# An attention and mixture-of-experts kernel: a new order of work in its attention part

## The chip, the core and the metric

The kernel runs on one core of a Trainium2 chip. Its five engines are TensorE (PE), VectorE (DVE), ScalarE (ACT), GpSimd (POOL) and SyncE (SP, which here only starts DMAs). The metric is the time of one execution on the device in microseconds.

## What is computed

Linear attention over 8 batches of 8 heads, 576 positions and 64 values a head, then two mixture-of-experts layers over the 4608 rows of 512 that come out. All inputs are float32.

```python
def _attn_ref(q, k, v):
    q_s = np.exp(q - np.max(q, axis=-1, keepdims=True))
    q_s = q_s / (np.sum(q_s, axis=-1, keepdims=True) + 1e-09)
    k_s = np.exp(k - np.max(k, axis=2, keepdims=True))
    k_s = k_s / (np.sum(k_s, axis=2, keepdims=True) + 1e-09)
    kv = np.einsum('bhsd,bhse->bhde', k_s, v)
    return np.einsum('bhsd,bhde->bhse', q_s, kv)
# x = attention output as rows [4608, 512]
# layer 1: rows with x @ w_skip > 0 go to expert argmax(x @ w_gate):
#          out = x + gate * (relu(x @ w1[e]) @ w2[e])
# layer 2: expert argmax of normalised x @ normalised embeddings / tau:
#          out = gate * (relu(x @ w1[e]) @ w2[e])
```

## The kernel before

**Stages.** The attention part makes the rows, routes them and scatters them to DRAM, sorted by expert (`rows`). Two expert stages follow, one for each layer. Each loops over experts and tiles of 128 rows. Order on an engine is the order of its program. Between engines only semaphores order the work. Every helper ends in `then_inc` of its semaphore and begins with `wait_ge` of what it needs.

**Supersteps.** The attention part runs in four supersteps (`SUP`, n from 0 to 3). Each handles two batches, 2n and 2n+1, as nine tiles (`G`, j from 0 to 8) of 128 positions by 512 values. Tiles 0 to 3 hold batch 2n, tiles 5 to 8 batch 2n+1, and tile 4 holds 64 positions of each.

**Keys of a batch b.** VectorE takes the maximum over positions: `k_fold` (L641), `k_partial` (L647, L648). TensorE transposes it into PSUM (`k_max_T`, L466), VectorE reduces it (`k_columns`, L658), TensorE spreads it over the partitions (`k_max_rows`, L475), and VectorE subtracts it from the keys (`k_subtract`, L668, L670, semaphore `ksub`). ScalarE takes the exponential (`exp_k`, L396, L398), TensorE multiplies by the values (`kv`, L492, in a first piece of three head pairs and a last of one), and VectorE divides by the sums (`kv_normal`, L689 to L693, semaphore `kvn`). The key steps use PSUM bank 6, which `kv` uses too (with a part of bank 7). Only batch 1 has its key steps in bank 0.

**Queries of a tile.** VectorE takes the maxima of both batches (`q_max`, L679, in two halves by heads, one semaphore count at the end), GpSimd subtracts them (`subtract_qmax`, L327), TensorE transposes (`q_T`, L506), ScalarE takes the exponential (`q_part`, L418, for tile 4 L415 and L416).

**Outputs of a tile.** TensorE multiplies by `kvn` (`mm`, L526), VectorE divides (`x_out`, L705 to L707) into x, TensorE transposes x (`x_T`, L536), ScalarE copies the transpose and squares x (`x_part`, L425, L427), TensorE makes the router's logits (`logits`, L549).

**Routing of a superstep.** VectorE makes norms from the squares (`norms`, L69 to L79 and L715 to L717), picks experts (`choose`, L723 to L741), TensorE counts (`ranks`, L561 to L567), VectorE computes positions (`place`, up to L767, semaphore `idx`), and GpSimd scatters nine tiles (L361). `choose` and `place` of superstep n run inside superstep n+1, and those of the last one behind it, followed by `sequence`, which makes the expert stage's tables.

**First weights.** The expert matmuls use weights split in a high part (rounded) and a low part (the rest), each in four pieces of 2048 columns. For the first expert GpSimd makes both parts of pieces 0 and 1 in eight strips (`split0`, L369, L371) at the end of the attention part, ahead of its last scatter. For pieces 2 and 3 ScalarE makes the high parts (L1144) and VectorE the low ones (L1375), both at the start of the expert stage.

**Loads.** All loads of keys, queries and values stand in SyncE's queue: keys of batch 0, queries of superstep 0, keys of batch 1, values of superstep 0, and for each later superstep two keys, queries, values, each behind a wait for the buffer.

## Time and profile before

| | us |
|---|---|
| median of three runs | 1198.61 |
| range of the runs | 1193.7 to 1199.18 |
| profiled execution, its time | 1197.08 |
| its span in the trace | 1195.3 |
| busy in the span: PE, DVE, ACT, POOL | 1047.2, 600.7, 418.8, 214.2 |
| mean granted TensorE clock | 0.956 |

The expert stages run from the first expert matmul (L1171) to the end, and TensorE is full there. The attention part comes before it. For that part a share of busy time says little, since the engines wait for one another in turn. It is read from the timeline, tile by tile, and from windows of one superstep each.

### The profile page before, as it was taken

To read this page: it belongs to the slowest core of one execution; us is meant where nothing else is said; L and a number is where in the kernel's file an instruction comes from. 1 tells how busy PE (TensorE), PEld (TensorE's weight loads), DVE (VectorE), ACT (ScalarE), POOL (GpSimd) and SP (SyncE) were. 2 spreads that over 40 slices of the span, in tenths; PEclk is the share of its full clock that TensorE was granted. 3 is DMA by queue.
4 is the path that set the end of the run, shared out by engine and by line. 5 is a ranking of instruction groups with operands and counts; after the bars stand their busy time and mean duration, and the time that the engine had idled before them with its cause. 6 is when DMAs were issued, how large, how long until landed. Compare 5 with 4: busy or idle time off the path is not lost.

```text
span 1195.3 us, 25244 instructions
## 1 busy us (share of the span) xinstructions
PE 1047.2 (88%) x5790; PEld 898.5 (75%) x5791; DVE 600.7 (50%) x1668; ACT 418.8 (35%) x733; POOL 214.2 (18%) x322
## 2 busy tenths in 40 slices
PE   1777778734997999999999949999999999999997
PEld 0677768723886888888888837888888888888886
DVE  7566575461656857585655564222525252225432
ACT  1233334331435444443533314223324242224421
POOL 3230524373001102010010000100101011001110
PEclk9989988966998999999999979999999999999999
DMA  9775750206625515243331013421525252214540
GB/s 228 213 245 156 226 166 19 80 38 240 201 66 180 198 50 210 70 152 108 114 128 62 35 63 133 149 70 62 192 83 179 85 171 106 70 62 153 182 146 29
DMA packets 109934, 153.03 MB, mean 128 GB/s; under 512 B 53127, under 2 KB 69511, under 8 KB 109904
## 3 DMA queue, kind: packets, MB, share of 16 engines
q1 hardware_dynamic: 86304, 72.01, 20.0%
q0 software_dynamic: 22384, 80.62, 18.9%
q8 instruction: 14, 0.23, 0.1%
q10 hardware_dynamic: 1216, 0.04, 0.1%
q14 instruction: 16, 0.13, 0.0%
HBM read 122.86 MB, written 30.83 MB: 129 GB/s over the span
## 4 chain that ended last, share of the span: by engine, by line
PE 81%; DVE 9%; issue 4%; ACT 2%; DMA 2%; POOL 1%; DVEq 0%; POOLq 0%; SPq 0%; ACTq 0%
PE ps L1171 31%; PE ps L1189 30%; PE ps L1201 5%; PE ps L526 3%; PE ps L492 3%; PE ps L1164 2%; PE ps L1218 2%; PE ps L506 1%; PE ps L1210 1%; DVE qmax L679 1%; ACT sq L427 1%; PE ps L536 1%; DVE kpart L647 1%; POOL rows L361 1%; DVE kpart L648 1%
## 5 line engine op out<-in xcount | busy, mean ns | idle before, releaser
L1189 PE MATMUL ps<-wts,hs 128*128 x1608 | 402.7, 400 | 1.6 <-DVE outb L1304 1.6
L1171 PE MATMUL ps<-wts,xs 128*128 x1608 | 382.9, 395 | 12.7 <-DVE wts L1277 7.3
L1171 PEld LDWEIGHTS ps<-wts,xs 128*128 128x128 f32 x1608 | 306.5, 191 | 78.3 <-issue 14.4
L1189 PEld LDWEIGHTS ps<-wts,hs 128*128 128x128 f32 x1608 | 292.6, 189 | 59.9 <-issue 2.5
L1282 DVE TENSOR_TENSOR xs<-ps,xs 128x512 fp32r<-128x512 f32 x69 | 47.7, 691 | 233.7 <-ACT xs L1089 233.7
L1127 ACT ACTIVATE hr<-ps 128x512 f32<-128x512 f32 x134 | 80.0, 597 | 229.5 <-PE ps L1171 225.5
L1096 ACT CAST hs<-ps 128x512 fp32r<-128x512 f32 x134 | 77.7, 582 | 212.8 <-PE ps L1189 145.9
L1288 DVE TENSOR_TENSOR hs<-ps,hs 128x512 fp32r<-128x512 f32 x134 | 91.9, 687 | 115.0 <-ACT hs L1096 109.8
L246 POOL DMA_DIRECT2D stage<-in_w x52 | 39.1, 753 | 388.9 <-DVE wts L1277 372.5
L1277 DVE TENSOR_TENSOR wts<-stage,wts 128x2048 f32 x48 | 107.5, 2284 | 0.0
L1082 ACT CAST wts<-stage 128x2048 f32 x48 | 89.1, 1906 | 0.5 <-issue 0.2
L1027 POOL DMA_INDIRECT out<-outb,idx x38 | 37.9, 998 | 224.8 <-DVE outb L1304 149.9
L1201 PE MATMUL ps<-ident,hr 128*128 128x128 f32 x536 | 69.5, 273 | 0.0
L1164 PE MATMUL ps<-ident,xa 128*128 128x128 f32 x276 | 42.3, 277 | 30.4 <-DMA xa<-rows 30.4
L1022 POOL DMA_INDIRECT rows<-outb,idx x29 | 31.0, 1068 | 193.0 <-DVEq L1353 153.2
L1201 PEld LDWEIGHTS ps<-ident,hr 128*128 128x128 f32 x536 | 61.6, 141 | 5.0 <-issue 0.2
L1164 PEld LDWEIGHTS ps<-ident,xa 128*128 128x128 f32 x276 | 34.5, 142 | 39.3 <-DMA xa<-rows 21.8
L425 ACT COPY xT<-ps 128x512 f32<-128x512 f32 x36 | 21.1, 585 | 116.1 <-PE ps L536 116.1
L361 POOL DMA_INDIRECT rows<-xb,idxA x36 | 38.0, 1056 | 108.9 <-DVE idxA L767 99.1
L327 POOL TENSOR_TENSOR qs<-qb,qmax 128x512 f32<-128x512 f32 x36 | 44.5, 1268 | 61.2 <-DVE qmax L679 58.8
L506 PE MATMUL ps<-ident,qs 128*128 128x128 f32 x144 | 25.5, 306 | 29.2 <-ACT eqT L418 18.6
L1089 ACT CAST xs<-ps 128x512 fp32r<-128x512 f32 x69 | 40.1, 581 | 31.2 <-PE ps L1164 31.2
(198 smaller groups left out, 1017.2 us busy)
## 6 DMA issues: line engine op xcount, KB each, us to landing
stage<-in_w POOLq DMA_DIRECT2D x52, 1024.0 KB, 7.3
xa<-rows SPq DMA_DIRECT2D x69, 256.0 KB, 2.7
xring<-rows SPq DMA_DIRECT2D x67, 258.0 KB, 2.9
vaug<-in_v SPq DMA_DIRECT2D x72, 128.0 KB
kb<-in_k SPq DMA_DIRECT2D x8, 1024.0 KB, 5.8
qb<-in_q SPq DMA_DIRECT2D x8, 1024.0 KB, 8.1
stage<-in_w SPq DMA_DIRECT2D x4, 1024.0 KB, 9.4
rows<-padrow SPq DMA_DIRECT2D x14, 258.0 KB, 4.2
```

Source lines behind the costliest of these rows:

```text
L327: pool.tensor_tensor(qs[:, j, :, :], qb[:, :, j, :], qmax[:, :, j:j + 1].to_broadcast([P, H, DH]), ALU.subtract).then_inc(s["qsub"], 1)
L361: pool.indirect_dma_start(rows, bass.IndirectOffsetOnAxis(ap=idxA[:, n % 2, j:j + 1], axis=0), xb[:, n % 2, j, :], None, bounds_check=last ...
L1082: nc.scalar.copy(chunk_of(0, x + 1, c), stage[:, c * WCH:(c + 1) * WCH]).then_inc(w_hi[c], 1)
L1096: nc.scalar.copy(hs[:, 0, 4 * half:4 * half + 4, :], ps[:, 3 + half, :].rearrange("p (c t) -> p c t", t=P)).then_inc(z["hs_hi"], 1)
L1127: nc.scalar.activation(hr[:, half * 512:(half + 1) * 512], ps[:, 1 + half, :], ACT.Relu).then_inc(z["relu"], 1)
L1164: i = nc.tensor.transpose(ps[:, 0, c * P:(c + 1) * P], xa[:, c * P:(c + 1) * P], ident[:, :])
L1171: i = nc.tensor.matmul(ps[:, 1 + half, :], xs[:, a, c, :], wts[:, bass.ds(x & 1, 1), w, c * F + half * 512:c * F + half * 512 + 512].rearr ...
L1189: i = nc.tensor.matmul(ps[:, 5, :], hs[:, a, c, :], wts[:, bass.ds(x & 1, 1), w, KC * F + c * D:KC * F + (c + 1) * D].rearrange("p o n -> ...
L1201: i = nc.tensor.transpose(ps[:, 3 + half, (c % 4) * P:(c % 4 + 1) * P], hr[:, c * P:(c + 1) * P], ident[:, :])
L1277: dve.tensor_tensor(chunk_of(1, x + 1, c), stage[:, c * WCH:(c + 1) * WCH], chunk_of(0, x + 1, c).bitcast(F32), ALU.subtract).then_inc(w_l ...
L1282: dve.tensor_tensor(xs[:, 1, :, :], ps[:, 0, :].rearrange("p (c t) -> p c t", t=P), xs[:, 0, :, :].bitcast(F32), ALU.subtract).then_inc(z[ ...
L1288: dve.tensor_tensor(hs[:, 1, cs, :], ps[:, 3 + half, :].rearrange("p (c t) -> p c t", t=P), hs[:, 0, cs, :].bitcast(F32), ALU.subtract).th ...
```

## The change

**ScalarE.** In the loop over tiles the exponential of tile j+1 now stands ahead of tile j-1's `x_part`, and in `x_part` the square stands ahead of the copy. The square waits for VectorE's output (`xev`). The ring of copies `xT` has four places instead of three.

**Opening.** Loads come as keys, queries, values of batch 0, then keys, queries, values of batch 1. `q_max` is split by tiles (0 to 4, 5 to 8), and each part signals. `kv(0)` needs only batch 0, and batch 1's key steps move into superstep 0, to bank 6. The embeddings' norm moves ahead of `k_subtract(0)`.

**Key steps.** On TensorE and VectorE the key steps of the next two batches stand one to three tiles later, and each `x_out` has at most one of them in front. `kv` of the odd batch moves from tile 0 to tile 1.

**First weights.** `split0` is gone. ScalarE makes the high parts of all four pieces in tiles 4 to 7 of superstep 3, VectorE the low parts of pieces 0 and 1 behind outputs 5 and 6. The low parts of pieces 2 and 3 stay at the start of the expert stage.

```diff
@@ loads, SyncE
-            load_q(0)
-            load_k(1)
-            load_v(0)
+            load_q(0, 0)
+            load_v(0, 0)
+            load_k(1)
+            load_q(0, 1)
+            load_v(0, 1)
@@ GpSimd
-                if j == 0:
-                    pool.wait_ge(s["qmax"], n + 1)
+                if j in (0, 5):
+                    pool.wait_ge(s["qmax"], 2 * n + 1 + j // 5)
...
-            for c in range(2):
-                pool.wait_ge(w_first[c], 16)
-            pool.wait_ge(s["ksub"], B)
-            pool.wait_ge(s["qsub"], G * SUP)
-            for i in range(KC * F // SPAN):
-                split0(i)
@@ ScalarE
-                act.wait_ge(s["tx"], g + 1)
-                if g >= 3:
-                    act.wait_ge(s["lg"], g - 2)
-                nc.scalar.copy(xT[:, g % 3, :, :], ps[:, 5, :].rearrange("p (c t) -> p c t", t=P)).then_inc(s["xT"], 1)
+                act.wait_ge(s["xev"], g + 1)
                 act.wait_ge(s["ssq"], g)
                 nc.scalar.activation(sq[:, :], xb[:, n % 2, j, 0:D], ACT.Square,
                                      accum_out=ssq[:, n % 2, j:j + 1]).then_inc(s["ssq"], 1)
+                act.wait_ge(s["tx"], g + 1)
+                if g >= 4:
+                    act.wait_ge(s["lg"], g - 3)
+                nc.scalar.copy(xT[:, g % 4, :, :], ps[:, 5, :].rearrange("p (c t) -> p c t", t=P)).then_inc(s["xT"], 1)
+
+            def first_high(c):
+                act.wait_ge(w_first[c], 16)
+                act.wait_ge(s["qsub"], G * SUP)
+                act.wait_ge(s["kv"], B)
+                nc.scalar.copy(wts[:, 0, 0, c * WCH:(c + 1) * WCH], stage[:, c * WCH:(c + 1) * WCH]).then_inc(w_hi[c], 1)
...
-                    x_part(n, j - 1)
-                    if j == 3 and not last:
-                        exp_k(2 * n + 2)
                     if j < G - 1:
                         q_part(n, j + 1)
-                if not last:
-                    q_part(n + 1, 0)
+                    elif not last:
+                        q_part(n + 1, 0)
+                    x_part(n, j - 1)
+                    if j == 1 and n > 0:
+                        exp_logits(n - 1)
+                    if j == 3 and n == 0:
+                        exp_k(1)
+                    if j == (6 if n == 0 else 4) and not last:
+                        exp_k(2 * n + 2)
+                    if j >= 4 and j < 4 + NCH and last:
+                        first_high(j - 4)
@@ TensorE
-                    pe.wait_ge(s["ksub"], min(b + 2 - b % 2, B))
+                    pe.wait_ge(s["ksub"], 1 if b == 0 else b + 2 - b % 2)
                     pe.wait_ge(s["ek"], b + 1)
-                    pe.wait_ge(s["v_in"], 16 * (2 + 2 * H) * (b // 2 + 1))
+                    pe.wait_ge(s[f"v_in{b % 2}"], (16 * H if b % 2 else 16 * (2 + H)) * (b // 2 + 1))
...
+                    if j == 1 and not first:
+                        kv(2 * n + 1, (0, 1, 2))
+                        kv(2 * n + 1, (3,))
+                    if j == 7 and not last:
+                        k_max_T(nxt + 1)
+                    if j == 8 and not last:
+                        k_max_rows(nxt + 1)
@@ VectorE
-                heads = slice(4 * part, 4 * part + 4)
...
+                js = slice(0, 5) if part == 0 else slice(5, G)
+                dve.wait_ge(s[f"q_in{part}"], (48, 16)[part] * (n + 1))
+                dve.tensor_reduce(qmax[:, :, js], qb[:, :, js, :], AX, ALU.max).then_inc(s["qmax"], 1)
+
+            def first_low(c):
+                dve.wait_ge(w_hi[c], 1)
+                dve.tensor_tensor(wts[:, 0, 1, c * WCH:(c + 1) * WCH], stage[:, c * WCH:(c + 1) * WCH],
+                                  wts[:, 0, 0, c * WCH:(c + 1) * WCH].bitcast(F32), ALU.subtract).then_inc(w_lo[c], 1)
```

ScalarE, superstep 1, around tiles 1 to 4, before (eqT: exponentials of a query tile; xT: copy of the transposed x; sq: square; ek: exponentials of keys):

```order
L427 ACTIVATE sq,ssq<-xb 128x512
L418 ACTIVATE eqT<-ps 128x512
L425 COPY xT<-ps 128x512
L427 ACTIVATE sq,ssq<-xb 128x512
L396 ACTIVATE ek<-ek 128x2048
L398 ACTIVATE ek<-ek 64x512
L415 ACTIVATE eqTm<-ps 128x4x64
L416 ACTIVATE eqTm<-ps 128x4x64
```

The same stretch now, where the lines of `q_part` are L403 to L406, of `x_part` L412 and L417 and of `exp_k` L384 and L386:

```order
L406 ACTIVATE eqT<-ps 128x512
L412 ACTIVATE sq,ssq<-xb 128x512
L417 COPY xT<-ps 128x512
L403 ACTIVATE eqTm<-ps 128x4x64
L404 ACTIVATE eqTm<-ps 128x4x64
L412 ACTIVATE sq,ssq<-xb 128x512
L417 COPY xT<-ps 128x512
L406 ACTIVATE eqT<-ps 128x512
```

The exponentials moved ahead of square and copy, and the key exponentials left this stretch for tile 4.

TensorE, end of superstep 0, before (kmax: spreading a batch's key maxima; kvn: outputs; vaug: keys times values):

```order
L475 MATMUL ps<-ident,kmax 128x128 x4
L506 MATMUL ps<-ident,qs 128x128 x4
L526 MATMUL ps<-kvn,eqT 128x130 x4
L536 MATMUL ps<-ident,xb 128x128 x4
L549 MATMUL ps<-router,xT 128x17 x4
L506 MATMUL ps<-ident,qs 128x128 x4
L526 MATMUL ps<-kvn,eqT 128x130 x4
L536 MATMUL ps<-ident,xb 128x128 x4
L549 MATMUL ps<-router,xT 128x17 x4
L492 MATMUL ps<-vaug,ek 128x130 x15
```

The same place now (L462 and L471 are the key maxima, L502 the queries, L520 the outputs, L530 and L543 x and logits, L488 keys times values):

```order
L462 MATMUL ps<-ident,kpart 128x128 x4
L530 MATMUL ps<-ident,xb 128x128 x4
L543 MATMUL ps<-router,xT 128x17 x4
L502 MATMUL ps<-ident,qs 128x128 x4
L520 MATMUL ps<-kvn,eqT 128x130 x4
L471 MATMUL ps<-ident,kmax 128x128 x4
L530 MATMUL ps<-ident,xb 128x128 x4
L543 MATMUL ps<-router,xT 128x17 x4
L488 MATMUL ps<-vaug,ek 128x130 x15
```

The spreading of the last key maxima moved behind the last outputs, two rows ahead of the next key-value sums.

VectorE, the opening from the first `k_columns` on, before:

```order
L658 TENSOR_REDUCE kmax<-ps 128x4
L668 TENSOR_TENSOR ek<-kb,ps 128x8x4x64
L670 TENSOR_TENSOR ek<-kb,ps 64x512
L679 TENSOR_REDUCE qmax<-qb 128x36 x2
L69 TENSOR_SCALAR ess<-ess 8x1
```

and now, from the end of the embeddings' norm on:

```order
L771 TENSOR_SCALAR xb<-xb,ess 8x512
L773 RECIPROCAL invtau<-taub 128x1
L665 TENSOR_TENSOR ek<-kb,ps 128x8x4x64
L667 TENSOR_TENSOR ek<-kb,ps 64x512
L673 TENSOR_REDUCE qmax<-qb 128x8x5
L782 COPY router<-ps 128x4x8
L686 TENSOR_SCALAR ksum<-ps 128x4
L687 RECIPROCAL ksum<-ksum 128x4
L690 TENSOR_TENSOR kvn<-ps,ksum 64x4x64 x2
L641 TENSOR_TENSOR t<-kb 128x1024
```

The embeddings moved ahead of the subtraction, and batch 1's fold (L641) behind the first division by the key sums.

## Rows read from the trace of the kernel before

**Rows 1.** Windows: length, busy (x) of PE PEld DVE ACT POOL, clock, DMA, GB/s.

```profile
0.00:45.77 45.77, 14.13 (x68) 11.93 (x70) 27.59 (x44) 8.18 (x10) 16.95 (x124) 1.00 0.92 238
45.77:99.45 53.68, 40.69 (x321) 39.28 (x321) 33.42 (x70) 20.23 (x41) 11.04 (x9) 0.90 0.75 229
99.45:153.87 54.42, 40.71 (x338) 39.43 (x338) 37.67 (x90) 20.57 (x42) 19.94 (x18) 0.94 0.59 175
153.87:211.24 57.37, 44.28 (x338) 43.21 (x338) 37.80 (x90) 20.57 (x42) 19.80 (x18) 0.85 0.30 83
211.24:248.73 37.49, 29.84 (x272) 29.12 (x272) 15.38 (x54) 14.64 (x36) 19.14 (x19) 1.00 0.17 65
```

**Rows 2.** Timeline, superstep 3, tiles 6 and 7: start, us, engine, line.

```profile
237.28 1.06 PE L526 MATMUL ps<-kvn,eqT 128*128 128x130 f32 x8
...
238.61 0.96 PE L549 MATMUL ps<-router,xT 128*128 128x17 f32 x8
238.81 0.58 ACT L425 COPY xT<-ps 128x512 f32<-128x512 f32 x1 [2.14 <-PE ps L536]
...
239.29 0.63 ACT L427 ACTIVATE sq<-xb 128x512 bf16<-128x512 f32 x1
...
239.91 0.59 ACT L418 ACTIVATE eqT<-ps 128x512 f32<-128x512 f32 x1
...
240.65 0.63 PE L506 MATMUL ps<-ident,qs 128*128 128x128 f32 x4 [1.07 <-ACT eqT L418]
...
241.11 1.06 PE L526 MATMUL ps<-kvn,eqT 128*128 128x130 f32 x8
```

**Rows 3.** Timeline, end of superstep 1 and start of 2.

```profile
143.98 3.60 PE L492 MATMUL ps<-vaug,ek 128*128 128x130 f32 x30
...
149.29 0.17 DVE L69 TENSOR_SCALAR half<-ssq 128x9 f32<-128x9 f32 x1 [5.23 <-ACT sq L427]
...
149.60 1.36 PE L492 MATMUL ps<-vaug,ek 128*128 128x130 f32 x10
...
152.55 0.16 DVE L689 TENSOR_SCALAR ksum<-ps 128x4 f32<-128x4 f32 x1
...
153.87 1.16 PE L526 MATMUL ps<-kvn,eqT 128*128 128x130 f32 x8 [2.47 <-DVE kvn L693]
```

**Rows 4.** Timeline, VectorE, one output of superstep 3.

```profile
238.37 0.17 DVE L705 TENSOR_SCALAR rsum<-ps 128x8 f32<-128x8 f32 x1 [2.71 <-PE ps L526]
...
238.57 0.20 DVE L706 RECIPROCAL rsum<-rsum 128x8 f32<-128x8 f32 x1
...
238.81 0.69 DVE L707 TENSOR_TENSOR xb<-ps,rsum 128x512 f32<-128x512 f32 x1
```

**Rows 5.** Timeline, the opening.

```profile
17.00 5.01 DVE L679 TENSOR_REDUCE qmax<-qb 128x36 f32<-128x2304 f32 x2
...
26.47 1.19 DVE L641 TENSOR_TENSOR t<-kb 128x1024 f32<-128x1024 f32 x1
...
36.75 7.62 PE L492 MATMUL ps<-vaug,ek 128*128 128x130 f32 x40 [3.08 <-DVE ek L670]
```

**Rows 6.** Groups by line and shape up to 284 us: busy, mean ns.

```profile
L396 ACT ACTIVATE ek<-ek 128x2048 f32<-128x2048 f32 x8 | 15.2, 1904 | 21.7 <-DVE ek L670 21.7
...
L398 ACT ACTIVATE ek<-ek 64x512 f32<-64x512 f32 x8 | 5.0, 620 | 0.0
```

**Rows 7.** Timeline, TensorE behind its longest wait of superstep 1.

```profile
121.60 1.08 PE L506 MATMUL ps<-ident,qs 128*128 128x128 f32 x4 [3.74 <-ACT eqTm L416]
```

**Rows 8.** Timeline, from the last norms to the first expert matmul.

```profile
248.73 1.04 DVE L69 TENSOR_SCALAR half<-ssq 128x9 f32<-128x9 f32 x1 [1.99 <-ACT sq L427]
...
257.98 0.23 DVE L723 COPY lg<-ps 128x72 f32<-128x72 f32 x1
...
263.12 0.17 DVE L767 CAST idxA<-posf 128x9 uint32<-128x9 f32 x1 [0.17 <-DVE posf L763]
...
285.92 8.52 PE L1171 MATMUL ps<-wts,xs 128*128 x24 [1.69 <-DVE xs L1282]
```

More of the change, by code:

```diff
@@ L47 @@
 SQRT_SEED = 532487669
-SPAN = 512
 class Steps:
@@ L236, in program @@
         w_first = [sem(f"w_first{c}") for c in range(NCH)]
+        w_hi = [sem(f"w_hi{c}") for c in range(NCH)]
+        w_lo = [sem(f"w_lo{c}") for c in range(NCH)]
         def w_load(eng, ex, c, arrived):
@@ L328, in subtract_qmax @@
                                    ALU.subtract).then_inc(s["qsub"], 1)
-            for j in range(G):
+            for j in range(5):
                 subtract_qmax(0, j)
@@ L352, in attention_gpsimd @@
             pool.nop().then_inc(s["tables"], 1)
+            for j in range(5, G):
+                subtract_qmax(0, j)
             last_row = pool.to_reg(NR * CAP - 1)
@@ L787, in attention_vector @@
                             ).then_inc(s["router"], 1)
-            for n in range(SUP):
+            kv_normal(0)
+            k_fold(1)
+            x_out(0, 0)
+            k_partial(1)
+            x_out(0, 1)
+            k_columns(1)
+            x_out(0, 2)
+            k_subtract(1)
+            q_max(0, 1)
+            dve.wait_ge(s["tables"], 1)
+            st.then(dve.tensor_copy(tok[:, :], toki[:, :]))
+            st.then(dve.tensor_scalar(tok[64:P, 4:5], tok[64:P, 4:5], float(S - 64), None, ALU.add))
+            x_out(0, 3)
+            k_fold(2)
+            kv_normal(1)
+            k_partial(2)
+            x_out(0, 4)
+            k_columns(2)
+            x_out(0, 5)
+            k_subtract(2)
+            q_max(1, 0)
+            x_out(0, 6)
+            k_fold(3)
+            k_partial(3)
+            x_out(0, 7)
+            k_columns(3)
+            x_out(0, 8)
+            q_max(1, 1)
+            k_subtract(3)
+            norms(0)
+            for n in range(1, SUP):
                 last = n == SUP - 1
@@ L1051, in gpsimd_part @@
                     pool.wait_ge(z["xa"], 16)
-                    for c in range(2):
-                        w_load(pool, pool.snap(second, min_val=0, max_val=2 * E - 1), c, w_in)
-                    for c in (2, 3):
+                    for c in range(NCH):
                         pool.wait_ge(w_lo[c], 1)
```

208 lines of the change are left out of this document (88 added, 120 removed).

## The prediction

> **What bounds the kernel now.** I read first the split of the span [rows 1], cut at the first group of output matmuls of each superstep (45.77, 99.45, 153.87, 211.24), at the start of the last norms (248.73) and at the first expert matmul (285.92). The attention part is everything before 285.92. The rest, 909.4 of the 1195.3 us, runs code that the change touches only in the split of the first expert's weights. In the attention part no engine is full: in the superstep from 99.45, TensorE is busy 40.7 and VectorE 37.7 of 54.4 us, ScalarE 20.6. It is a ring of waits, and the reader should find it in one tile's turn [rows 2]. TensorE does outputs (L526) at 237.28, x transposes and logits to 239.57; ScalarE copies x (238.81), squares it (239.29) and only then takes the exponential of the next tile (239.91 to 240.50); TensorE's next query transposes (L506) stand waiting for that until 240.65, and the outputs follow at 241.11. The turn is 3.83 us. TensorE's own part is 2.29 (237.28 to 239.57) and 0.46 (240.65 to 241.11), 2.75 in all. So about 1.08 us of every turn is ScalarE's order, not its load: its three operations need 1.69 of 3.83.
>
> Then the seams of the supersteps [rows 3]: from 143.98 TensorE sums keys times values, transposes and makes logits until 150.96, while the norms run on VectorE from 149.29 to 152.55; VectorE's division of the key-value sums follows, and outputs start at 153.87 after a 2.47 us wait.
>
> **ScalarE's order.** The exponential of tile j+1 now stands ahead of tile j-1's square and copy. Its input (L506) is ready while TensorE is still at outputs and x transposes, so it costs ScalarE nothing and TensorE stops waiting: the turn falls from 3.83 towards 2.75, where nothing else is late. The square now waits for VectorE's output, not for TensorE's transpose; it stands ahead of the copy, and what is queued behind it is the copy, hence the transposes of the next tile. VectorE's three instructions of a tile take 1.13 us (238.37 to 239.50 [rows 4]), well inside 2.75. What is late next differs by stage.
>
> **Supersteps 1 and 2.** They carry the key steps for the next two batches, and VectorE is next: 37.7 us busy in 54.4 [rows 1]. Its work does not change. On top of it come the gaps between instructions that wait for one another: 238.37 plus 0.17 to 238.57 is 0.03 [rows 4], over 90 instructions (x90) some 3 us; the wait for the first outputs, 1.1; and the seam. There the change adds a wait: the last key transposes (kbc of batch 2n+3) move from tile 6 to tile 8, and they share PSUM bank 6 with the key-value sums, so the sums now stand behind VectorE's last key subtraction. Behind that subtraction TensorE has 6.9 us of sums, transposes and logits (143.98 to 150.96 [rows 3]), while VectorE has output 1.2, ScalarE's square 0.8 (0.63 and the read of its sum), norms 3.3: VectorE pauses 0.8 and about 1.7. Add 1 for key columns and rows that come late from TensorE. The sum is 37.7 + 3 + 1.1 + 2.5 + 1 = 45.3; I take 46, since a hand walk forgets pauses. The bounds are 41 (VectorE's work and gaps alone) and 54.4 (nothing gained). TensorE fits: nine turns of 2.75, two key-value groups of 5 and key steps and ranks of 3.5 are some 38. Superstep 1 gains 54.4 - 46 = 8.4. Superstep 2 took 57.4 with a mean granted clock of 0.85, against 0.94 in superstep 1 [rows 1]; with fewer and shorter waits I let that go too, and it gains 11.4.
>
> **Opening and superstep 0.** Now: subtraction of batch 0 ends at 17.00, maxima of both query batches to 22.0, embeddings until 26.47, then the whole key chain of batch 1 (26.47 to 36.7), and only then the first key-value sums, 7.62 us, and outputs at 45.77 [rows 1, 5]. In the changed order the embeddings (4.5, of which 1.2 lie under TensorE's transposes) stand ahead of the subtraction, which ends at 17.0 + 3.3 = 20.3; exponentials 1.9 and 0.6 [rows 6] give 22.9, sums 7.6 give 30.5, division 1.3 and a start give outputs at 33. Values of batch 0 are loaded before keys of batch 1; k0, q0 and v0 are 3.8 MB, at the 238 GB/s of [rows 1] 16 us plus the first microseconds, under 22.9. So outputs start 12.8 us earlier.
> Most of that is owed back inside superstep 0, because batch 1's key chain moved there. VectorE's work there is 33.4 [rows 1] plus fold, maxima, columns and subtraction of one batch, 6.3 (10.3 in the opening less TensorE's 2.5 and 1.5 lost beside GpSimd), plus 2.3 of query maxima: 42. Gaps 3. Then it waits: outputs 0 and 2, 2.3; the sums of batch 1, which themselves wait for the subtraction and ScalarE's exponential, 2.4; column transposes of batch 2, which stand behind three tiles of logits, 3.8, and its rows, 1.5; and then TensorE waits some 8 us for the maxima of batch 3, which stand behind a subtraction and a query maximum. That gives TensorE a slow clock [rows 7] and VectorE a wait of 4 for outputs 8, and the seam costs 4 more. Sum 63: superstep 1 starts at 96 instead of 99.45. I take a gain of 3.5. Ends: 0 (all owed back) and 9.5 (no slow clock, TensorE's wait half as long).
>
> **Superstep 3** has no key steps: 37.5 from first outputs to norms [rows 1]. Eight turns could each drop 1.08, but ScalarE now also writes the high parts of the first weights, four pieces of the size of L396 (1.9 [rows 6]) in turns 4 to 7: 1.69 + 1.9 = 3.6 a turn, so these four gain only 0.2. 4 x 1.08 + 4 x 0.2 = 5.1: 32.4. VectorE's two low parts, 2.3 each, lie between outputs and fit in turns of 3.6.
>
> **The tail.** With GpSimd's split in progress the norms took 9.25 us (248.73 to 257.98 [rows 8]); without it they took 3.26 (149.29 to 152.55 [rows 3]). The split is gone from GpSimd: 6.0 less, of which I keep 5.6, since the last logits may now end the wait. What follows (choice, places, scatter, loads, first expert matmul at 285.92, 22.8 after the indices at 263.12) stays; the low parts of the second weight half still stand there on VectorE.
>
> **The sum.** 3.5 + 8.4 + 11.4 + 5.1 + 5.6 = 34.0. The profiled execution took 1197.1 (span 1195.3), so 1163. The median of the runs, 1198.6, lies 1.5 above it; the runs reach from 1193.7 to 1199.2, and I leave the forecast at 1163.
>
> **Rivals.**
> (1) GpSimd against the norms. Query maxima come in two parts, and GpSimd's last four query subtractions now end about where norms start in supersteps 1 and 2 (it first issues nine scatters). If they overlap, norms grow by up to 6.0, of which the seam's 1.7 us of slack hides some: 4 each, some more elsewhere beside folds. Two or three times: 10 less gained, 1173.
> The Trainium skill has the rule, in "SBUF — State Buffer", "Who interferes with whom": VectorE's instructions with two SBUF inputs or in a two-port mode and GpSimd's shut each other out for whole instructions; the trace agrees, 9.25 against 3.26 us for the same instructions.
> (2) VectorE alone bounds supersteps 1 and 2 (41 to 43), superstep 0 gains 9: 1150 to 1153. For it: nothing on VectorE is added. Against it: two seams with real waits.
> (3) The turn does not shorten in the supersteps with key steps, because ScalarE meets the key exponentials (2.5 us, in turn 4) before the next tile's exponential and VectorE's chain of steps keeps its old pace. Then only superstep 3, the tail and the opening gain: 14, so 1183.
> (4) Slower. After a wait of 3.74 us the four query transposes took 1.08 instead of 0.6 us [rows 7], so TensorE ran at 1.2 and not 2.4 GHz. The new waits (8 us in superstep 0, two at each seam) could leave it at 1.2 GHz for most of supersteps 0 to 2. Its work there at 2.4 GHz is some 38 us each; at 1.2 the periods would become 76 instead of 54. The gain of 34 is used up once TensorE spends some 70 us more than before at 1.2 GHz on work that is late (half of it is loss), and at 90 us the time is 1208. Against it: the share of TensorE's work in a superstep rises from 38/54 to 38/46, and superstep 0 alone has a wait longer than now.
> The Trainium skill, "TensorE: Matmul & The Clock Gate", "HAM oscillation — how this bites in real kernels", says that loops whose matmul groups are parted by waits are thrown back to the slow clock in every round. By it rival 4 would be the likely one; by the rows the clock is 0.94 in a superstep with four such waits.
> (5) Little changes: SyncE's one queue now has two maxima loads and two value loads in a row, each behind a wait; if batch data came 10 us late in three supersteps the gain would fall under 6. Against it: the DMA share is 0.59 and 0.30 in supersteps 1 and 2 [rows 1].
>
> **How the numbers follow.** Forecast case 1163 (within 1156 to 1170) 0.48; rival 1 0.17; rival 2 0.17; rival 3 0.10; rival 4 0.04; rival 5 0.04. The ends of the unknown costs: supersteps 0 to 2 at 0, 4.4 and 7.4 give 1175; at 9.5, 12 and 15 they give 1150. The range 1149 to 1179 leaves out most of rival 3, and 4 and 5. A measurement tells about 0.5%, 6 us, from no change: faster 0.92, same 0.04, slower 0.04.
>
> **What would show it.** Turns of 2.75 to 3 us between output groups in the first half of superstep 3, 3.6 in its second; periods of 46 in supersteps 1 and 2 with the wait before L506 on the exponential gone and VectorE over 80% busy; outputs from 33; superstep 0 of 63 with a long TensorE wait on the key maxima late in it; norms of 3.3 at the end, with idle GpSimd; first expert matmul near 252, and 909 us behind it as before. I am wrong if the periods stay above 50, if norms take over 4 us, if the time before 33 is set by a load, or if the part behind the first expert matmul changes.

## The result

| | before | after |
|---|---|---|
| median of four runs each, us | 1197.93 | 1159.26 |
| range of the runs | 1193.7 to 1199.18 | 1156.18 to 1164.83 |
| profiled execution, its span | 1195.3 | 1154.6 |

The ratio over the runs is 0.9688, with a 95% interval of 0.964 to 0.9737: 3.1% faster. The forecast was 1163 us.

**Windows of after**, cut as in [rows 1] at the first outputs of each superstep and at the last norms (length, busy (x) of PE PEld DVE ACT POOL, clock, DMA, GB/s):

```profile
0.00:28.93 28.93, 10.25 (x61) 9.22 (x62) 15.93 (x38) 5.05 (x7) 9.22 (x101) 1.00 1.04 230
28.93:95.20 66.27, 46.72 (x331) 45.51 (x329) 42.63 (x76) 24.22 (x44) 17.55 (x34) 0.82 0.86 236
95.20:139.36 44.16, 40.39 (x339) 39.40 (x339) 35.76 (x89) 21.52 (x42) 18.44 (x18) 0.92 0.78 213
139.36:183.66 44.30, 40.41 (x338) 39.39 (x338) 35.76 (x89) 21.52 (x42) 18.63 (x18) 0.92 0.47 131
183.66:213.45 29.79, 27.94 (x260) 27.44 (x260) 19.44 (x56) 21.22 (x39) 12.55 (x9) 1.00 0.21 81
```

The opening (0 to 28.93) is 16.8 us shorter than before's 45.77, superstep 0 is 12.6 longer than 53.68. Supersteps 1 and 2 fell from 54.42 and 57.37 to 44.16 and 44.30, superstep 3 from 37.49 to 29.79. TensorE's busy time in superstep 1 hardly moved (40.7 and 40.4): its waits went.

**One turn in superstep 3**, timeline of after (start, us, engine, line), the place of [rows 2]:

```profile
203.63 1.06 PE L520 MATMUL ps<-kvn,eqT 128*128 128x130 f32 x8
...
204.84 0.59 ACT L406 ACTIVATE eqT<-ps 128x512 f32<-128x512 f32 x1
...
205.78 0.63 PE L502 MATMUL ps<-ident,qs 128*128 128x128 f32 x4
...
205.94 0.58 ACT L417 COPY xT<-ps 128x512 f32<-128x512 f32 x1
...
206.25 1.06 PE L520 MATMUL ps<-kvn,eqT 128*128 128x130 f32 x8
```

Outputs follow outputs after 2.62 us (203.63 to 206.25). The exponential of the next tile runs at 204.84, under TensorE's logits, and the query transposes that need its bank start at 205.78 straight behind the logits. No line of TensorE has a wait. ScalarE's copy (205.94) now comes last, when TensorE is already at the next tile.

**The seam**, end of superstep 1 in after, the place of [rows 3]:

```profile
136.58 1.36 PE L488 MATMUL ps<-vaug,ek 128*128 128x130 f32 x10
...
138.03 0.16 DVE L686 TENSOR_SCALAR ksum<-ps 128x4 f32<-128x4 f32 x1 [3.63 <-PE ps L488]
...
139.36 1.16 PE L520 MATMUL ps<-kvn,eqT 128*128 128x130 f32 x8 [0.98 <-DVE kvn L690]
```

The outputs of superstep 2 wait 0.98 us for the division of the key-value sums, where they waited 2.47.

**The opening** of after, the place of [rows 5]:

```profile
15.28 2.25 DVE L665 TENSOR_TENSOR ek<-kb,ps 128x2048 f32<-128x2048 f32 x1
...
20.70 6.55 PE L488 MATMUL ps<-vaug,ek 128*128 128x130 f32 x40 [4.77 <-ACT ek L386]
...
28.93 1.06 PE L520 MATMUL ps<-kvn,eqT 128*128 128x130 f32 x8
```

The first key-value sums start at 20.70 instead of 36.75, behind ScalarE's exponentials, and no longer behind batch 1's key steps.

**The tail** of after, the place of [rows 8]:

```profile
213.45 0.17 DVE L68 TENSOR_SCALAR half<-ssq 128x9 f32<-128x9 f32 x1 [2.23 <-ACT sq L412]
...
216.71 0.23 DVE L720 COPY lg<-ps 128x72 f32<-128x72 f32 x1
...
221.85 0.17 DVE L764 CAST idxA<-posf 128x9 uint32<-128x9 f32 x1 [0.16 <-DVE posf L760]
...
245.10 5.18 PE L1187 MATMUL ps<-wts,xs 128*128 x12 [1.89 <-DVE xs L1298]
```

Norms take 3.26 us (213.45 to 216.71) where they took 9.25, and the indices are there 8.40 us after the start of the norms, not 14.39.

The account, from the same marks in both traces, against the prediction's terms:

| stretch | before | after | gain | predicted |
|---|---|---|---|---|
| opening and superstep 0 | 99.45 | 95.20 | 4.25 | 3.5 |
| superstep 1 | 54.42 | 44.16 | 10.26 | 8.4 |
| superstep 2 | 57.37 | 44.30 | 13.07 | 11.4 |
| superstep 3 to norms | 37.49 | 29.79 | 7.70 | 5.1 |
| norms to indices | 14.39 | 8.40 | 5.99 | 5.6 |
| indices to first expert matmul | 22.80 | 23.25 | -0.45 | 0 |
| expert stages | 909.38 | 909.50 | -0.12 | 0 |
| sum | 1195.3 | 1154.6 | 40.7 | 34.0 |

### The profile page after: what moved, and what is told of

Same layout as the page of the kernel before. It is cut to its first block, busy times and chain, and to the rows that moved or that the text cites. A ratio compares the mean times of both kernels' runs of the same rounds, so it can differ in the third digit from the quotient of the medians.

```text
span 1154.6 us, 25349 instructions
## 1 busy us (share of the span) xinstructions
PE 1043.9 (90%) x5790; PEld 897.1 (78%) x5791; DVE 594.9 (52%) x1670; ACT 425.0 (37%) x735; POOL 195.9 (17%) x305
## 3 DMA queue, kind: packets, MB, share of 16 engines
q1 hardware_dynamic: 86304, 72.01, 21.7%
## 4 chain that ended last, share of the span: by engine, by line
PE 84%; DVE 7%; issue 4%; DMA 2%; ACT 1%; POOL 1%; DVEq 0%; POOLq 0%; SPq 0%; ACTq 0%
PE ps L1187 32%; PE ps L1205 31%; PE ps L1217 5%; PE ps L488 4%; PE ps L1180 3%; PE ps L520 2%; PE ps L543 2%; PE ps L1234 2%; PE ps L1226 1%; PE ps L502 1%; PE ps L530 1%; DVE qmax L673 1%; POOL rows L366 1%; DVE ek L665 1%; DMA kb<-in_k 1%
## 5 line engine op out<-in xcount | busy, mean ns | idle before, releaser
L488 PE MATMUL ps<-vaug,ek 128*128 128x130 f32 x320 | 47.4, 317 | 15.8 <-DVE ek L667 6.9
L488 PEld LDWEIGHTS ps<-vaug,ek 128*128 128x128 f32 x320 | 45.7, 231 | 16.4 <-issue 9.1
L366 POOL DMA_INDIRECT rows<-xb,idxA x36 | 42.7, 1187 | 90.0 <-DVE idxA L764 80.3
L331 POOL TENSOR_TENSOR qs<-qb,qmax 128x512 f32<-128x512 f32 x36 | 39.7, 1138 | 57.8 <-DVE qmax L673 57.8
```

The source lines that it names most:

```text
L366: pool.indirect_dma_start(rows, bass.IndirectOffsetOnAxis(ap=idxA[:, n % 2, j:j + 1], axis=0), xb[:, n % 2, j, :], None, bounds_check=last ...
L488: i = nc.tensor.matmul(kv_ps[:, r, 0:2 * (DH + 1)], ek[:, slot, 2 * r:2 * r + 2, :].rearrange("p h d -> p (h d)"), vaug[:, g, 2 * r:2 * r ...
```

## Experiments

The question was which part of the change brings the gain, since four came together (ScalarE's order, the opening, the key steps' places, the first weights). Every kernel but e2 starts from the changed kernel or from one made of it. Nothing of the computation is left out in any. Ratios are against runs of before on the same chip: its medians were 1195.42 us beside e1 to e4, 1196.12 beside e5 to e8 and 1194.5 beside e9 and e10. The after of the result ran beside a before of 1197.93, so a difference of 2 or 3 us between its median and that of an experiment says little. e5 to e8 ran on one chip and can be compared among themselves. The lengths of the stretches, from marks taken in each trace as above (superstep 3 ends at the norms; us):

| kernel | first outputs | superstep 0 | 1 | 2 | 3 | norms to indices | to expert matmul |
|---|---|---|---|---|---|---|---|
| before | 45.77 | 53.68 | 54.42 | 57.37 | 37.49 | 14.39 | 22.80 |
| after | 28.93 | 66.27 | 44.16 | 44.30 | 29.79 | 8.40 | 23.25 |
| e1 | 29.33 | 77.20 | 55.85 | 54.01 | 41.32 | 8.40 | 22.95 |
| e2 | 45.92 | 46.06 | 45.64 | 46.76 | 31.28 | 17.32 | 22.67 |
| e3 | 28.71 | 66.05 | 44.15 | 44.31 | 27.82 | 18.80 | 22.82 |
| e4 | 29.97 | 63.29 | 44.15 | 44.31 | 29.78 | 8.39 | 22.82 |
| e5 | 44.01 | 47.79 | 45.81 | 47.58 | 29.79 | 8.40 | 23.03 |
| e6 | 28.92 | 63.06 | 46.62 | 42.14 | 31.01 | 8.68 | 23.37 |
| e7 | 44.60 | 44.79 | 42.94 | 46.76 | 29.78 | 8.40 | 23.20 |
| e8 | 28.83 | 67.53 | 44.85 | 47.45 | 31.17 | 8.41 | 22.92 |
| e9 | 30.33 | 72.84 | 54.33 | 57.50 | 39.66 | 8.40 | 22.70 |
| e10 | 45.27 | 44.99 | 42.94 | 43.48 | 29.01 | 8.86 | 22.77 |

### e1: everything but ScalarE's order

```diff
@@ x_part: copy ahead of square, as before
-                act.wait_ge(s["xev"], g + 1)
-                square
                 act.wait_ge(s["tx"], g + 1)
                 copy
+                square
@@ loop over tiles
+                    x_part(n, j - 1)
                     if j < G - 1:
                         q_part(n, j + 1)
                     elif not last:
                         q_part(n + 1, 0)
-                    x_part(n, j - 1)
```

> The changed kernel with ScalarE's old order in every tile turn: copy, square, then the exponential of the next tile; key steps, opening and first weights stay as changed. Theory (the ring through ScalarE set the turn, the new key steps alone only move work): turns of 3.8 us come back, supersteps 1 and 2 take about 52 us instead of 44.2, superstep 3 about 38 instead of 29.8 (its four turns with a weight piece become 3.8 + 1.9), superstep 0 about 70 instead of 66.3; 1159 grows by 28, to about 1187. Rival (the new place of the key steps made the gain in supersteps 1 and 2): these stay at 44 to 46, and only superstep 3 grows, to a total of about 1168.

Measured: 1201.99 us (1201.24 to 1203.62, 7 runs), ratio 1.0061 [1.0041, 1.0082]. The other three parts together make the kernel slower. That is the theory's direction by some 15 us more than it said, and the rival fell. Against before, e1's marks give: opening and superstep 0 7.1 us longer (106.53 against 99.45, with a clock of 0.76 in superstep 0 where before had 0.90), supersteps 1 and 2 together 1.9 shorter, superstep 3 3.8 longer, norms to indices 6.0 shorter. So most of the loss lies in the opening and superstep 0. TensorE in superstep 1 of e1, timeline:

```profile
118.04 1.06 PE L519 MATMUL ps<-kvn,eqT 128*128 128x130 f32 x8
...
121.41 0.63 PE L501 MATMUL ps<-ident,qs 128*128 128x128 f32 x4 [1.31 <-ACT eqT L406]
121.88 1.06 PE L519 MATMUL ps<-kvn,eqT 128*128 128x130 f32 x8
122.77 0.60 PE L461 MATMUL ps<-ident,kpart 128*128 128x128 f32 x4
...
125.75 0.63 PE L501 MATMUL ps<-ident,qs 128*128 128x128 f32 x4 [1.94 <-ACT eqTm L404]
126.21 2.02 PE L519 MATMUL ps<-kvn,eqTm 128*128 128x130 f32 x12
```

The wait of L501 on ScalarE's exponential is back (1.31 and 1.94 us here, 7.7 in six waits in this superstep), and where a key step (L461 at 122.77) stands between outputs and x transposes the turn is 4.33 us (121.88 to 126.21) instead of 3.84 (118.04 to 121.88): in this ring everything ahead of the x transposes delays ScalarE's copy, and so the exponential behind it. In these turns the key steps' new place is itself a cost under ScalarE's old order.

### e2: ScalarE's order alone, on the kernel before

```diff
-                    x_part(n, j - 1)
-                    if j == 3 and not last:
-                        exp_k(2 * n + 2)
                     if j < G - 1:
                         q_part(n, j + 1)
-                if not last:
-                    q_part(n + 1, 0)
+                    elif not last:
+                        q_part(n + 1, 0)
+                    x_part(n, j - 1)
+                    if j == 3 and not last:
+                        exp_k(2 * n + 2)
```

with the square ahead of the copy and four places in `xT`.

> The kernel before with ScalarE's new order alone (exponential first, square ahead of copy, four copies in the ring); key steps, opening, GpSimd's split of the first weights as before. Theory: superstep 3 falls from 37.5 to about 29, supersteps 0 to 2 from 53.7, 54.4 and 57.4 to about 49 each, the tail with slow norms stays at 14.4; together about 27 less, 1171. Rival (the key steps had to move first, since two of them in front of one output hold TensorE): supersteps 0 to 2 gain 2 us each at most, only superstep 3 gains 8; about 1185.

Measured: 1166.22 us (1166.12 to 1166.58), ratio 0.9767 [0.9732, 0.9802]: 29.2 us less than before on the same chip, of the 38.7 that the whole change brings. The rival fell; the theory's supersteps of 49 us came out as 46, and its total of 1171 as 1166. Windows of supersteps 0 and 1:

```profile
45.92:91.98 46.06, 38.70 (x320) 37.93 (x320) 33.32 (x70) 21.14 (x41) 11.03 (x9) 0.93 0.86 262
91.98:137.62 45.64, 39.98 (x338) 39.14 (x338) 36.19 (x90) 21.42 (x42) 19.01 (x18) 0.93 0.72 209
```

Superstep 1 starts at 91.98, 3.2 us earlier than in after, with the old opening still in place. Superstep 0 took 53.68 before and takes 46.06 by ScalarE's order alone. The tail grew from 14.39 to 17.32: the norms now come earlier, at 215.66, and GpSimd's split (until 228.5) covers more of what follows them.

### e3: first weights split by GpSimd again

```diff
+            for c in range(2):
+                pool.wait_ge(w_first[c], 16)
+            pool.wait_ge(s["ksub"], B)
+            pool.wait_ge(s["qsub"], G * SUP)
+            pool.wait_ge(s["kv"], B)
+            for i in range(KC * F // SPAN):
+                split0(i)
-                    if j >= 4 and j < 4 + NCH and last:
-                        first_high(j - 4)
-                    first_low(0)
-                    first_low(1)
```

> The changed kernel with the first weights' split as before: pieces 0 and 1 on GpSimd in eight strips behind the last query subtractions, pieces 2 and 3 on ScalarE and VectorE at the start of the expert stage. Theory (GpSimd's elementwise work holds up VectorE's norms): norms of 9 us instead of 3.3 at the end, so the indices come 6 us later or, where the split is not done by then, the last scatter waits for it; superstep 3 one or two us shorter without the weight pieces on ScalarE; in sum 4 to 6 us slower than the changed kernel, 1164. Rival (the norms were slow for another reason, such as the wait for the last squares): norms stay at 3.3 and the total falls by 1 to 2 us.

Measured: 1167.23 us (1164.26 to 1174.27), ratio 0.9794 [0.9743, 0.9845], 8 us above after by the medians; four runs spread over 10 us, so the size is rough. The trace is clearer: superstep 3 is 2.0 us shorter without the pieces on ScalarE and VectorE, the stretch from norms to indices 10.4 longer. Timeline at the start of the norms:

```profile
211.35 1.27 POOL L379 TENSOR_TENSOR wts<-stage,wts 128x512 fp32r<-128x512 f32 x1
211.41 1.24 DVE L71 TENSOR_SCALAR nrm<-nt 128x9 uint32<-128x9 uint32 x1
```

VectorE's 128x9 instruction beside GpSimd's takes 1.24 us; the same one took 0.17 in after. Taking the split from GpSimd is worth 10.4 - 2.0 = 8.4 us in the trace; the theory had the sign, and 4 to 6 us.

### e4: batch 2's key transposes ahead by one tile in superstep 0

```diff
-                    if j == (5 if first else 3) and not last:
+                    if j == (4 if first else 3) and not last:
                         k_max_T(nxt)
-                    if j == (6 if first else 4) and not last:
+                    if j == (5 if first else 4) and not last:
                         k_max_rows(nxt)
```

> The changed kernel with batch 2's key transposes in superstep 0 one tile earlier on TensorE (behind the outputs of tile 4 and 5, ahead of the block of three tiles of logits). Theory (superstep 0 is long because VectorE stands 4.7 us before the column maxima of batch 2, and batch 3's maxima, for which TensorE later waits 8.2 us, come late by as much): superstep 0 falls from 66.3 to 61 or 62, the total by 4 to 5, to about 1155. Rival (TensorE's wait for batch 3's maxima is set by loads or by GpSimd beside the partial maxima): superstep 0 stays within 1 us of 66.3.

Measured: 1154.38 us (1154.14 to 1155.34), ratio 0.9668 [0.9633, 0.9703]. TensorE's waits for the key maxima in superstep 0 of e4 (us in total, times, longest):

```profile
PE ps L462 <- DVE kpart L648: 6.2, 2, 5.0
```

In after they were 9.4, the longest 8.2 (shown below), and VectorE's wait of 4.7 for batch 2's column transposes is gone altogether. Superstep 0 shrank by 3.0 us (4 to 5 were expected), the first outputs came 1.0 later though nothing ahead of them was edited, so superstep 1 starts 1.9 us earlier (93.26), and all other stretches stayed within 0.5. So part of the long wait does stem from batch 2's transposes that queue behind three tiles of logits, as the prediction's working of superstep 0 has it.

### e5: the old opening, all else as in after

```diff
@@ loads
             load_q(0, 0)
-            load_v(0, 0)
+            load_q(0, 1)
             load_k(1)
-            load_q(0, 1)
+            load_v(0, 0)
             load_v(0, 1)
@@ VectorE
-            embeddings()
             k_subtract(0)
             q_max(0, 0)
+            q_max(0, 1)
+            embeddings()
+            k_fold(1)
+            k_partial(1)
+            k_columns(1)
+            k_subtract(1)
```

and on TensorE and ScalarE batch 1's key steps and exponential ahead of the first outputs, with batch 2's and 3's at tiles 1, 2, 5 and 6 of superstep 0.

> The changed kernel with the opening and superstep 0 of the kernel before (both batches' keys first, one block of query maxima, key steps of superstep 0 in their old places); ScalarE's new order, the key steps of supersteps 1 and 2 and the first weights stay as changed. Theory after the run with ScalarE's order alone, whose superstep 1 began at 92.0 against 95.2: the opening by single batches gives back more than it gains, so here outputs start at 46, superstep 1 at 92, and the total is about 3 us under the changed kernel, 1156. Rival (single batches gain as the prediction had it, and the 3 us lie in other places): superstep 1 starts at 98 or later, the total is 3 us or more above the changed kernel.

Measured: 1158.69 us (1157.91 to 1160.13), ratio 0.9691 [0.9663, 0.9719]: no different from after, where the theory had 1156. Superstep 1 starts at 91.80, 3.4 us ahead of after's 95.20, as the theory had it, but supersteps 1 and 2 gave that back:

```profile
91.80:137.61 45.81, 42.03 (x339) 41.04 (x339) 35.74 (x89) 21.28 (x42) 18.51 (x18) 0.89 0.75 204
137.61:185.19 47.58, 43.68 (x338) 42.66 (x339) 35.84 (x89) 21.40 (x42) 18.75 (x18) 0.86 0.45 122
```

Their granted clock is 0.89 and 0.86 where after had 0.92 and 0.92, and TensorE's busy time is larger by 1.6 and 3.3 us for the same instructions. By the total of this run alone the opening is neither a gain nor a loss.

### e6 and e7: query maxima behind the norms, with the new and the old opening

```diff
             x_out(0, 8)
-            q_max(1, 1)
             k_subtract(3)
             norms(0)
+            q_max(1, 1)
...
                     k_columns(nxt + 1)
-                    q_max(n + 1, 1)
...
                 norms(n)
+                if not last:
+                    q_max(n + 1, 1)
```

e7 is e5 with this edit.

> The changed kernel with VectorE's second part of the query maxima (2.3 us) moved behind the norms of each superstep, out of the way of the last key subtraction. Theory (the seam's wait, 4.1 us in superstep 0 and 1.4 in 1 and 2, is for that subtraction, and VectorE stands 5.5 and 3.6 us later in the same seam): superstep 0 falls by 2.3, supersteps 1 and 2 by 1.4 each, total about 5 less, 1154. Rival (GpSimd's last four query subtractions then come too late for tile 5, or the seam is bound by TensorE's own sums): total unchanged or slower.

> Both of the two edits (old opening and superstep 0, second query maxima behind the norms). If both theories hold, the gains add: superstep 1 starts at 92, supersteps 1 and 2 take 42.8, total about 6 us under the changed kernel, 1153. If the maxima gave their gain only in superstep 0 of the changed opening, 1156.

Measured: e6 1156.24 us (1155.3 to 1158.48), ratio 0.9676 [0.9647, 0.9705]; e7 1152.33 us (1151.06 to 1153.84), ratio 0.9634 [0.9607, 0.9662]. The edit takes 3.2 us out of superstep 0 (66.27 to 63.06), since a query maximum no longer stands ahead of the subtraction that the key-value sums wait for. The two kernels differ in the opening alone, ran on the same chip, and their runs do not overlap: the old opening is 3.9 us better by the medians, and superstep 1 starts 2.6 earlier (89.39 against 91.98). The starts of superstep 1 in e2 and e5 against after say the same. What the edit saves in superstep 0 was expected at 2.3. The 1.4 us expected in each of supersteps 1 and 2 did not show: in e6 they took 46.62 and 42.14 us at clocks of 0.85 and 0.96, in e7 42.94 and 46.76 at 0.96 and 0.85, where after had 44.16 and 44.30 at 0.92 both times. TensorE's two waits ahead of the last key-value sums, 0.96 and 1.44 us in superstep 1 of after, became one of 1.8 in e6, so the wait for the subtraction did not go, and the change of the clock is larger than what was left to gain.

### e8: the copy ahead of the square, exponential still first

```diff
-                act.wait_ge(s["xev"], g + 1)
-                square
                 act.wait_ge(s["tx"], g + 1)
                 copy
+                square
```

> The changed kernel with ScalarE's copy ahead of the square again, the exponential still first of the three. Theory (only the exponential's place is on the ring): within 2 us of the changed kernel, 1159, at most the last norms 0.6 later in each superstep. Rival (the square ahead of the copy matters, since the copy waits for TensorE's transposes and would hold the square and the norms): supersteps 1 and 2 grow by 1 us or more each, superstep 3 by 2, 1163 or more.

Measured: 1162.21 us (1160.18 to 1163.68), ratio 0.9717 [0.9687, 0.9747], 3 us above after by the medians, whose own runs reach 1164.83. In the trace superstep 0's norms start at 91.77 instead of 84.35, because the last square stands behind a copy that waits for the x transposes (in after at 90.23), which stand behind key-value sums, and superstep 0 is 1.3 longer, superstep 3 by 1.4. Superstep 1 is 0.7 longer at a clock of 0.96 and superstep 2 3.2 longer at 0.89. The seam shows it without the clock: at the start of superstep 2 (141.21) TensorE waits 2.47 us for the division behind the norms, as before and in e9, and 0.98 in after and e2, where the square stands first. The theory, that only the exponential's place counts, allowed 2 us; its rival had 1163 or more and 1 us or more in each of supersteps 1 and 2. The time lies between them, and the wait of 1.5 us at each seam is the rival's mechanism: the square's place is worth that, the exponential's place is the large part.

### e9: e1 with the key steps behind the x transposes

Those of batch 1, at tiles 1 and 2 of superstep 0, stay ahead of them.

```diff
+                    if j >= 1:
+                        x_T(n, j - 1)
                     if j == (5 if first else 3) and not last:
                         k_max_T(nxt)
...
-                    if j >= 1:
-                        x_T(n, j - 1)
```

> The kernel with ScalarE's order undone (first experiment, 1202), and TensorE's two kinds of key steps moved from ahead of the x transposes to behind them. Theory (with the old ScalarE order, everything between the outputs and the x transposes lies on the ring, so a key step of 0.44 us makes that turn 4.27 instead of 3.84; behind the transposes it lies under ScalarE's 1.7): those turns return to 3.84, three or four per superstep, and each of supersteps 0 to 2 falls by 1.5 to 2, total about 1197. Rival (the 4.27 us come from VectorE's side): turns stay 4.27 and the total 1202.

Measured: 1196.11 us (1194.51 to 1199.88, 10 runs), ratio 1.0013 [0.9996, 1.0029]: some 5 us less than e1, each against its own before (1.6 against 6.6 above it). The theory's total (1197) came, but not all of its stretches. TensorE around the same key step:

```profile
116.86 1.06 PE L519 MATMUL ps<-kvn,eqT 128*128 128x130 f32 x8
...
118.20 0.60 PE L461 MATMUL ps<-ident,kpart 128*128 128x128 f32 x4
...
120.76 0.50 PE L519 MATMUL ps<-kvn,eqTm 128*128 128x130 f32 x3
```

The key step (L461) stands behind the x transposes, and the turn is 3.90 us (116.86 to 120.76) instead of 4.33. Twelve key steps moved, which at 0.43 us each is 5.2, an estimate. Superstep 0 is 4.4 us shorter than in e1 (its clock is 0.81 against 0.76) and superstep 1 1.5 shorter, but superstep 2 is 3.5 longer, at a clock of 0.88 against 0.94, where 1.5 to 2 less were expected. The turn is shown; how much of the 5 us in the totals it makes and how much the clock stays open. Against before, e9's marks give: opening and superstep 0 3.7 us longer (103.17 against 99.45), supersteps 1 and 2 the same, superstep 3 2.2 longer (the pieces on ScalarE, whose load counts in this ring), tail 6.0 shorter.

### e10: e7 with logits in pairs

```diff
-                    if j == (3 if first else 4):
-                        logits(n, 0)
-                        if not first:
-                            logits(n, 1)
-                    if j >= (3 if first else 4):
+                    if first:
+                        if j == 3:
+                            logits(n, 0)
+                        if j >= 3:
+                            logits(n, j - 2)
+                    elif j in (4, 5):
+                        logits(n, 2 * j - 8)
+                        logits(n, 2 * j - 7)
+                    elif j > 5:
                         logits(n, j - 2)
```

> The fastest version so far (old opening, query maxima behind the norms, 1152.3) with the block of three tiles of logits in tile 4 of supersteps 1 to 3 spread as two and two over tiles 4 and 5. Theory (TensorE's granted clock falls out of that block of twelve narrow matmuls, and the superstep with a mean clock of 0.85 took 46.8 us against 42.9 at 0.96): without the block both supersteps stay at 0.95 or more and take about 43, total about 1149. Rival (the clock falls for another reason, as from the lighter turns around the block): one of the two supersteps again has a clock under 0.9 and takes over 45, total within 1 us of 1152.

Measured: 1149.18 us (1148.52 to 1149.53), ratio 0.962 [0.9592, 0.9649], the lowest median of the study, though its interval overlaps e7's. The time came out as the theory said, the clock did not. Windows of supersteps 1 and 2:

```profile
90.26:133.20 42.94, 39.18 (x339) 37.81 (x339) 35.82 (x89) 21.32 (x42) 19.16 (x20) 0.96 0.87 222
133.20:176.68 43.48, 40.19 (x338) 39.42 (x339) 35.94 (x89) 21.29 (x42) 18.68 (x19) 0.92 0.65 164
```

The clock there is 0.96 and 0.92, where the theory wanted 0.95 or more in both. In superstep 2 it falls all the same, behind the first pair of logits (149.07 to 150.78):

```profile
151.52 1.94 PE L518 MATMUL ps<-kvn,eqT 128*128 128x130 f32 x8
```

These outputs took 1.94 us instead of 1.06. And e6, e7 and e8 each had a superstep at 0.96 with the three tiles of logits in one block. So the theory's cause isn't shown: the block need not make the clock fall, and without it the clock can fall too.

## Why the prediction came out as it did

**The ring of waits: right in kind.** The exponential's place set the turn. Undone (e1), the turn is 3.84 again, alone (e2) it brings 29.2 us. The turn without it was given as towards 2.75 and is 2.62, since TensorE's pipelined part is a little shorter than the two pieces added.

**Supersteps 1 and 2: right, 1.8 and 1.7 us too cautious.** VectorE is busy 35.76 of 44.16 us, 81% (over 80% was named), and the rest is these four waits, 6.4 in all, and gaps of 2.0:

```profile
DVE ksum L686 <- PE ps L488: 3.6, 1, 3.6
DVE rsum L702 <- PE ps L520: 1.3, 1, 1.3
DVE half L68 <- ACT sq L412: 0.8, 1, 0.8
DVE kmax L655 <- PE ps L462: 0.7, 1, 0.7
```

Its work was taken as 37.7 us. It is 1.9 less, of which the partial maxima make 1.5: 0.69 us for each of the four in after, while before's second pair of a superstep took 1.43 each, beside GpSimd's query subtractions. Timeline of before, superstep 1:

```profile
129.20 10.99 POOL L327 TENSOR_TENSOR qs<-qb,qmax 128x512 f32<-128x512 f32 x9 [1.20 <-DVE qmax L679]
...
130.28 1.43 DVE L647 TENSOR_TENSOR kpart<-t 128x512 f32<-128x512 f32 x1
...
131.74 1.43 DVE L648 TENSOR_TENSOR kpart<-kpart,kb 64x512 f32<-64x512 f32 x1
```

Gaps were taken as 3 (2.0), waits as 1.1 + 2.5 + 1 = 4.6 (6.4): 45.3 - 1.9 - 1.0 + 1.8 = 44.2.

**Opening and superstep 0: the size right by luck, the attribution wrong. This is the step that failed.** The prediction had the outputs at 33 and superstep 1 at 96; they came at 28.93 and 95.20. The outputs came 4 us earlier and superstep 0 took 3 us longer, which nearly cancels. The embeddings took 2.7 us (12.61 to 15.28), not 4.5, with nothing of GpSimd beside them, and the first key-value sums 6.55, not 7.62. Superstep 0 took 66.27 instead of 63: waits of 22.0 where the working has 18.0, gaps 1.6 where it has 3. The wait named in it is there:

```profile
PE ps L462 <- DVE kpart L648: 9.4, 2, 8.2
...
PE ps L488 <- DVE ek L667: 4.1, 1, 4.1
```

and on VectorE

```profile
DVE ksum L686 <- PE ps L488: 9.0, 2, 5.5
DVE rsum L702 <- PE ps L520: 5.8, 3, 4.3
DVE kmax L655 <- PE ps L462: 4.7, 1, 4.7
DVE ek L665 <- PE ps L471: 2.0, 1, 2.0
```

8.2 us on the key maxima (8 predicted), and the query transposes behind it (75.23) took 1.09 us instead of 0.6. What failed is the ascription: the section credits the single-batch opening with the gain of 3.5. e2 gives 7.5 us for the same stretch by ScalarE's order, with the old opening (99.45 to 91.98); the new opening gives back about three of them (e2 3.2, e5 3.4, e7 against e6 2.6). The prediction counted what the new order moves into superstep 0, but not that ScalarE's order would have shortened the old superstep 0 as well: the base for that term was the kernel before, where it had to be the kernel before with the faster ring.

**Key steps between outputs.** The prediction gave them no term. Under the old ScalarE order each one ahead of the x transposes makes its turn 0.43 us longer (e1 against e9). Under the new one supersteps 1 and 2 are 1.5 and 2.5 us shorter in after than in e2, at clocks of 0.92 and 0.93. In e2 TensorE waits for the key maxima, 3.1 us in superstep 1 and 4.1 in superstep 2, and in after it does not, so the new places seem to help there; they and the new split of the query maxima weren't tried apart.

**Superstep 3: term mis-sized.** The turn was to grow to 3.6 us with a weight piece on ScalarE, since 1.69 + 1.9 is 3.6. It stayed at 2.61 to 2.66 (201.02, 203.63, 206.25, 208.91), because with the exponential first the copy may fall behind: ScalarE's backlog shows only at the end, as one wait of TensorE of 1.47 us for the copy at 212.94. The gain was 7.7, not 5.1. e3 bears it out: without the pieces the superstep is only 2.0 us shorter. In e9, with the copy ahead of the exponential, the same pieces cost 2.2 on top of the ring.

**The tail: right.** 5.6 predicted, 5.99 measured, and e3 brings the long norms back. From the indices to the first expert matmul nothing moved: 21.7 us of it are TensorE's wait for rows that come back from DRAM.

**Rivals.** GpSimd against the norms at the seams (1) did not come: the 128x9 groups have 171 ns in superstep 1, as before. VectorE as sole bound (2) comes nearest, at 44.2 against its 41 to 43, but superstep 0 did not gain 9. The unshortened turn (3) fell with e2, though e1 shows what it would look like. The slow clock (4) shows most in superstep 0 (0.82), with 0.92 in supersteps 1 and 2, but it comes back at each seam. In superstep 1 of after the key-value sums stand behind waits of 0.96 and 1.44 us:

```profile
129.28 5.27 PE L488 MATMUL ps<-vaug,ek 128*128 128x130 f32 x30 [1.44 <-DVE ek L667]
```

The granted clock from 130.5 to 132.0 is 0.50. The same 30 matmuls took 3.60 us before [rows 3], so the fall costs some 1.7 us there. That is rival 4's mechanism at a small size. The Trainium skill, "TensorE: Matmul & The Clock Gate", "HAM oscillation — how this bites in real kernels", describes a loop that waits 3 to 5 us for its loads in every round and starts each round at the slow clock. The trace agrees for superstep 0, where the clock is 0.50 behind the waits of 4.1 us (41.76) and 8.2 us (71.90). The page's waits are longer than any in supersteps 1 and 2; the prediction's sentence on it left that out, and so made rival 4 likelier by it than the page does. Late loads (5): no wait on a load of keys, queries or values is in the trace behind the first one, 2.9 us at 8.06.

## What to carry to other kernels

In a ring of engines, put first on each engine the operation that another waits for, and let those nobody waits for fall behind: one swap on ScalarE, busy 20.6 of 54.4 us, was worth three quarters of all that this change brought. When several edits come at once, take each one's gain against the kernel with the largest of them in place, and run that pair; the opening was a loss of about 3 us that the sum hid. Ask of each work moved into a queue what stands behind it there, as with the query maximum ahead of a subtraction (3.2 us) and the key transposes behind three tiles of logits (2 to 3 us).

## What was not expected of the hardware

**The clock can fall inside dense work.** TensorE in superstep 1 of after:

```profile
110.43 0.66 PE L530 MATMUL ps<-ident,xb 128*128 128x128 f32 x4 [0.39 <-DVE xb L704]
110.92 3.01 PE L543 MATMUL ps<-router,xT 128*128 128x17 f32 x24
113.77 1.09 PE L502 MATMUL ps<-ident,qs 128*128 128x128 f32 x4
114.65 1.94 PE L520 MATMUL ps<-kvn,eqT 128*128 128x130 f32 x8
```

The only wait of TensorE since the first outputs at 95.20 is the 0.39 us at 110.43. Then the three tiles of logits took 3.01 us where the same ones took 2.75 in superstep 3, the next query transposes 1.09 instead of 0.63 and outputs 1.94 instead of 1.06: the lower level of 1.2 GHz instead of 2.4. Supersteps 1 and 2 with the same instructions took 42.1 and 42.9 us at a mean of 0.96 (e6, e7), 44.2 and 44.3 at 0.92 (after), and 45.8 to 47.6 at 0.85 to 0.89 (e5, e6, e7); e8, with its longer seam, took 44.9 at 0.96 and 47.5 at 0.89. That is as large as most of the edits tried here, and it may be why after's own runs reach from 1156 to 1165. What decides it stays open.

**VectorE holds up GpSimd's scatter.** Timeline of after, GpSimd and VectorE in superstep 3:

```profile
202.23 0.97 POOL L366 DMA_INDIRECT rows<-xb,idxA  x1 [0.30 <-issue]
...
203.16 2.28 DVE L677 TENSOR_TENSOR wts<-stage,wts 128x2048 fp32r<-128x2048 f32 x1
...
203.50 2.79 POOL L366 DMA_INDIRECT rows<-xb,idxA  x1 [0.30 <-issue]
```

An indirect DMA's issue took 2.79 us beside VectorE's subtraction with two SBUF inputs, and 0.97 in the turns before it (2.93 and 2.77 beside two more such subtractions, at 206.60 and 227.91). The Trainium skill, "SBUF — State Buffer", "Who interferes with whom", says that such an instruction takes only the read side of the shared port, and infers that it doesn't hold up the generation of descriptors; this trace differs, and the measurement decides. The same section of the Trainium skill says that VectorE's instructions in a two-port mode or with two SBUF inputs and GpSimd's shut each other out for whole instructions. e3 agrees: a 128x9 instruction of VectorE took 1.24 us beside GpSimd's of 1.27, and 0.17 without it.
